# First pair of heads: TensorE order, VectorE order, the queue of the first Q load and eight more zero products

## What was changed

It changes only the start and pair 0. On TensorE eight zero products stand between the third and the fourth group of pair 0's scores, and pair 0's first two transpose units come before the first group of pair 1's scores, as in all other pairs. On VectorE the reciprocals of pair 0 stand between the maxima of its groups. The three loads of pair 0's Q are issued from ScalarE's queue, at the head of its list, and no longer from SyncE's.

```diff
+FILL_LATE = 8
...
             load_k(0, 0)
-            load_q(0, 0)
             load_weights(0)
             load_k(1, 1)
             load_q(1, 1)
...
+            for h in range(2):
+                half = slice(HD * h, HD * h + HD)
+                act.dma_start(qbd[0][half, :, half], qT[0, half, 0:NBOTH * BLOCK].rearrange("d (b q) -> d b q", b=NBOTH)).then_inc(q_in[0], 16)
+            act.dma_start(qd[0][:], qT[0, :, NBOTH * BLOCK:SEQ]).then_inc(q_in[0], 16)
             act.wait_ge(warm_zero, 2)
             act.activation(warm[:, 1:2], warm[:, 0:1], ACT.Exp)
...
             reciprocals(0, 0, 0)
-            for g in range(2, NG):
-                maxima(0, 0, g)
-            for s in range(1, NSUM):
-                reciprocals(0, 0, s)
+            maxima(0, 0, 2)
+            reciprocals(0, 0, 1)
+            maxima(0, 0, 3)
+            reciprocals(0, 0, 2)
...
             def pair(n, t):
-                if isinstance(n, int) and n == 0:
-
-                    scores_ready(n + 1, 1 - t)
-                    scores(n + 1, 1 - t, 0)
                 transposes(n, t, 0)
                 transposes(n, t, 1)
-                if not (isinstance(n, int) and n == 0):
-                    scores_ready(n + 1, 1 - t)
-                    scores(n + 1, 1 - t, 0)
+                scores_ready(n + 1, 1 - t)
+                scores(n + 1, 1 - t, 0)
                 transposes(n, t, 2)
...
-            for g in range(2, NG):
-                scores(0, 0, g)
+            scores(0, 0, 2)
+            for _ in range(FILL_LATE):
+                pe.matmul(psO[:, 1, 0:P], still[:], still[:], start=True, stop=True)
+            scores(0, 0, 3)
             pe.wait_ge(consts, NCONST)
             pe.wait_ge(zeroed, NZERO)
             pair(0, 0)
```

## What the kernel has to compute

```python
def _attn_ref(q, k, v):                      # q, k, v: 4 x 8 heads x 576 x 64
    scores = scale * np.matmul(q, k.transpose(0, 1, 3, 2))
    mask = block_i >= block_j                # blocks of 64 positions
    scores = np.where(mask, scores, -1000000000.0)
    scores = scores - np.max(scores, axis=-1, keepdims=True)
    attn = np.exp(scores)
    attn = attn / (np.sum(attn, axis=-1, keepdims=True) + 1e-09)
    return np.matmul(attn, v)

def _moe_ref(x, w1, w2, w3, w_out):          # x: 2304 x 512, F = 768
    h = np.maximum(np.maximum(x @ w1, x @ w2), x @ w3)
    return h @ w_out

def _moe2_ref(x, w_skip, w_gate, w1, w2):    # 8 experts, F = 1024
    do_compute = x @ w_skip > 0
    e_idx = np.argmax(x[do_compute] @ w_gate, axis=1)
    # rows with do_compute: x + softmax weight * (relu(x @ w1[e]) @ w2[e]); the others: x
```

## Where the time went without the edit

| | |
|---|---|
| time, median of 3 runs | 593.62 us (593.61 to 596.24) |
| the profiled execution's own time | 595.8 us |
| its span in the trace | 594.0 us |
| PE (TensorE) busy | 571.9 us, 96% of the span |
| DVE (VectorE) busy | 397.6 us, 67% |
| POOL (GpSimd) busy | 255.4 us, 43% |
| ACT (ScalarE) busy | 242.6 us, 41% |
| chain that ended last | PE 78%, ACT 6%, DVE 5%, issue 4%, DMA 4% |

### Profiler output for the unedited kernel

The page is one execution under the profiler, slowest core; times in us unless marked ns, Lnnn a source line. Parts: engine busy times, 40 slices in busy tenths (PEclk is TensorE's granted clock), DMA queues, the critical chain, the costliest instruction groups (busy, mean ns, idle before and its releaser), DMA issues.

```text
span 594.0 us, 11974 instructions
## 1 busy us (share of the span) xinstructions
PE 571.9 (96%) x3505; PEld 477.1 (80%) x3505; DVE 397.6 (67%) x1111; ACT 242.6 (41%) x612; POOL 255.4 (43%) x291
## 2 busy tenths in 40 slices
PE   7999999999999999999999999999999997999994
PEld 5666666666678999998998999899899975777772
DVE  4687787878772131884687377488549878488881
ACT  4576666757661221112112113111211452477661
POOL 3767767686761210221222023023113331288884
PEclk9999999999999999999999999999999999999997
DMA  5253534435313002002001100200101630799910
GB/s 169 66 153 88 149 109 127 131 108 151 88 45 140 33 1 106 2 1 81 27 0 37 71 0 0 106 0 0 71 36 45 248 116 4 295 411 417 379 37 19
DMA packets 32620, 60.39 MB, mean 102 GB/s; under 512 B 13821, under 2 KB 20093, under 8 KB 29392
## 3 DMA queue, kind: packets, MB, share of 16 engines
q1 hardware_dynamic: 30736, 57.61, 28.0%
q0 software_dynamic: 1856, 2.44, 1.3%
HBM read 50.36 MB, written 11.45 MB: 104 GB/s over the span
## 4 chain that ended last, share of the span: by engine, by line
PE 78%; ACT 6%; DVE 5%; issue 4%; DMA 4%; SPq 1%; DVEq 1%; POOL 0%; ACTq 0%; POOLq 0%
PE psS L1459 38%; PE psT L1504 8%; PE psO L1339 8%; PE psT L1360 7%; PE psS L1295 4%; PE psS L1504 4%; ACT prob L759 4%; PE psS L1306 4%; DVE wL L1151 2%; PE psT L1528 2%; DMA rows<-token_list 2%; DMA raw<-wexp 2%; DVE hid L1166 1%; PE psO L1386 1%; PE psS L1528 1%
## 5 line engine op out<-in xcount | busy, mean ns | idle before, releaser
L1459 PE MATMUL psS<-xsH,WH 128*128 128x384 f32 x432 | 146.0, 338 | 1.2 <-ACT m L825 1.2
L1459 PE MATMUL psS<-xsL,WH 128*128 128x384 f32 x432 | 144.7, 335 | 0.0
L1459 PE MATMUL psS<-xsH,WL 128*128 128x384 f32 x432 | 144.7, 335 | 0.0
L643 POOL TENSOR_TENSOR hL<-hmax,hH 128x384 fp32r<-128x384 f32 x36 | 43.2, 1201 | 210.0 <-ACT hH L829 200.3
L1030 DVE SCALAR_TENSOR_TENSOR dot_junk<-xo,w9b 128x512 bf16<-128x512 f32 x135 | 104.5, 830 | 0.1
L576 POOL TENSOR_SCALAR prob<-prob,rinv 128x576 f32<-128x576 f32 (+2 forms) x144 | 81.3, 582 | 36.5 <-DVE rinv L954 36.5
L959 DVE TENSOR_REDUCE nmax<-psS 128x1 f32<-128x576 f32 (+2 forms) x144 | 66.3, 507 | 25.4 <-PE psS L1295 20.4
L1459 PEld LDWEIGHTS psS<-xsH,WH 128*128 128x128 f32 x432 | 81.2, 188 | 1.6 <-ACT m L825 1.4
L1459 PEld LDWEIGHTS psS<-xsL,WH 128*128 128x128 f32 x432 | 81.2, 188 | 0.2
L1459 PEld LDWEIGHTS psS<-xsH,WL 128*128 128x128 f32 x432 | 81.1, 188 | 0.0
L759 ACT ACTIVATE prob<-psS,nmax 128x576 f32<-128x576 f32 (+2 forms) x144 | 76.6, 547 | 9.5 <-DVE nmax L959 9.5
(11 more groups left out here) (191 smaller groups left out, 894.7 us busy)
## 6 DMA issues: line engine op xcount, KB each, us to landing
raw<-wexp SPq DMA_DIRECT2D x24, 1024.0 KB, 9.9
wst<-wpack SPq DMA_DIRECT2D x16, 384.0 KB, 3.3
kraw<-kT SPq DMA_DIRECT2D x16, 288.0 KB, 3.2
out<-xo SPq DMA_DIRECT2D x18, 256.0 KB, 2.1
x_rows<-xo SPq DMA_DIRECT2D x18, 256.0 KB, 2.3
vd<-v_main SPq DMA_DIRECT2D x16, 256.0 KB, 3.0
qd<-qT SPq DMA_DIRECT2D x16, 192.0 KB, 2.6
w9b<-w SPq DMA_DIRECT2D x1, 2304.0 KB, 8.9
```

The source lines that it names most:

```text
L643: pool.tensor_tensor(hL[:, j, :], hmax[j % 2][:], f32(hH[:, j, :]), ALU.subtract).then_inc(h_lo, 1)
L1459: last = pe.matmul(psS[:, m, 0:TB], w_up(wb, m, kc, j), xb[:, kc, :], start=(kc == 0 and r == 0), stop=(kc == DC - 1 and r == 2))
```

## A guess before measuring

TensorE was taken to bound the start and all after it. Transposes of units 2 and 3 near 15.95 instead of 18.40 us save 2.4 us, almost whole at the end: 591.4 us, range 589.9 to 593.7.

## Timing with the edit

Run time stayed within half a per cent, up by 0.44%.

| | before | after |
|---|---|---|
| median of 20 runs | 594.34 us (593.05 to 596.67) | 597.19 us (596.05 to 598.52) |
| ratio after/before | | 1.0044, 95% interval 1.0033 to 1.0054 |
| the profiled execution: its own time, span | 595.8, 594.0 us | 597.63, 595.8 us |
| PE busy | 571.9 us, 96% | 571.3 us, 96% |

The change made the kernel slower, by 0.44%. The 20 times of before lie in two clusters, 14 from 593.05 to 594.89 us and 6 from 595.76 to 596.67; the profiled run of before (595.8) belongs to the upper one. The 20 times of after lie in one.

A forecast was written before the change was run, and what follows sets the result against it.

The forecast's parts named there:

- a Q over 1 us late and a falling clock together: Rival at the start: Q shares DMA engines with weights and K, clock falls too; about 594.5 us, no chance of its own.
- this move is neutral: Start: loading Q from ScalarE changes nothing, since 44 zero products lead into pair 0's scores until about 5.9 us.
- some tenths: Start: what a Q delayed by traffic could cost, in tenths of a microsecond.
- the gain of 2.4 us: Pair 0: transposes of units 2 and 3 start near 15.95 us instead of 18.40, which saves 2.4 us.
- a clock that was to stay up at pair 1's first scores: TensorE stays at 2.4 GHz, scores done about 15.4 us; if it falls (3 in 10), only 0.4 us saved.
- an earlier start of the next transposes: Transposes of units 2 and 3 start near 15.95 us, not 18.40, after VectorE's copy of unit 0.
- The loss and gain of the start do reach the end: Whole kernel: TensorE bounds all after the start, so pair 0's saving reaches the end almost whole.
- the forecast's reason, work in TensorE's gaps: Pair 0: eight zero products and seven transposes of units 0 and 1 fill TensorE's idle gaps, keeping 2.4 GHz.
- VectorE's copy of unit 0: Next link after the scores: held behind the last reciprocals, from about 15.2 us, 0.70 us long.

## Looking back

### Why the prediction was wrong

The forecast was 591.4 us, with 2% for a loss of over 0.5%. A loss stood in it only as a rival: a Q over 1 us late and a falling clock together, at about 594.5 us. Measured: 597.19 us, 2.85 us more than before.

**The main cause: moving the first Q load to ScalarE's queue made Q late.** Undoing that move alone, with the rest of the change kept, gives 593.21 us, ratio 0.9973 to the kernel before; making that move alone gives 597.53 us, ratio 1.0044, the ratio of the whole change. TensorE waited 2.9 us for Q, in a start-up stretch that had had no such wait, and the end moved with the start.

**The step that failed first: that this move is neutral, because TensorE's 44 zero products at the start cover Q's arrival, and that traffic could cost some tenths.** It is true that Q had been covered, until about 5.9 us. In the kernel before, its last load was issued at 2.67 us, ahead of the weights (timeline: start us, length us, queue), and landed 2.8 us later:

```profile
1.22 1.41 SPq L408 DMA_DIRECT2D qbd<-qT  x2
2.67 0.59 SPq L409 DMA_DIRECT2D qd<-qT  x1
3.31 0.44 SPq L419 DMA_DIRECT2D wst<-wpack  x1
```

```profile
qd<-qT SPq DMA_DIRECT2D x1, 192.0 KB, 2.8
```

But the move also let SyncE's queue run ahead with the first weights, pair 1's K and Q, and V. The timeline of the changed kernel:

```profile
0.77 1.41 ACTq L800 DMA_DIRECT2D qbd<-qT  x2
1.22 0.42 SPq L420 DMA_DIRECT2D wst<-wpack  x1
1.70 0.58 SPq L413 DMA_DIRECT2D kraw<-kT  x1
2.22 0.62 ACTq L801 DMA_DIRECT2D qd<-qT  x1
2.32 1.39 SPq L409 DMA_DIRECT2D qbd<-qT  x2
3.75 0.60 SPq L410 DMA_DIRECT2D qd<-qT  x1
4.39 0.58 SPq L416 DMA_DIRECT2D vd<-v_main  x1
...
```

Before, Q stood ahead of all these in one queue, behind the first K alone, and that order was its priority. Now 384 KB of weights and pair 1's 288 KB of K are issued ahead of Q's last 192 KB, and more right behind it. That load was issued 0.45 us earlier than before and took 6.4 us to land; with SyncE made to wait for it before it issued the rest, it took 3.0 us, and the kernel 592.90 us. So the traffic is the cause, and not ScalarE's queue; which of the other loads weighs most was not tested. The Trainium skill, page "DMA: Bandwidth & Descriptors", section "Queues, rings and completion order", says that SyncE's and ScalarE's rings lie on the same 16 DMA engines, and that each engine goes round the queues it has work for. The trace agrees with the sharing: the DMA engines were full, at 332 GB/s, from 6 to 8 us while Q was still out; the going round itself no view here shows. The forecast gave this some tenths of a microsecond without adding up the bytes.

**The late Q then cost the clock too.** TensorE stood idle from 5.91 to 8.76 us, and the granted clock fell; the first scores took 2.80 us on the chain, at a granted clock of 0.58 on average, where they took 1.54 and 1.57 us in two further profiled runs of the unchanged kernel. The forecast had a late Q and a falling clock together only in its rival, and put its price about 2.7 us too low.

**The step that failed second: the gain of 2.4 us, from a clock that was to stay up at pair 1's first scores and an earlier start of the next transposes, was counted against a run that was not typical.** The profiled run of before took 595.8 us, 2.2 us more than the 593.62 that the forecast subtracted from. In it the clock had fallen to 0.51 at pair 1's first scores, which took 3.15 us. Profiled twice more, the unchanged kernel took 593.47 and 594.64 us, had the clock at 1.00 there, and needed 1.71 us. The 20 times of before bear this out: 14 have a median of 593.9 us, the other 6 one of 596.4, and in the profiled run pair 0's V products start 2.4 us later than in the two others. So most runs had no such loss to win back. Against the profiled run the forecast gain does hold: with Q back on SyncE's queue the V products start 2.7 us ahead of it (1.65 us from the clock, 0.97 from the new order, by the table below). The warning stood in the times: the profiled execution's own time was near the top of the three.

**What the other parts gain can now be read off.** From the end of pair 0's first scores to the start of its V products, by the chain and the timeline, each worked out as a difference:

| kernel | first scores end | V products start | between |
|---|---|---|---|
| unchanged, clock fell (595.8 us) | 8.03 | 23.70 | 15.67 |
| unchanged, two further runs | 7.24, 7.29 | 21.26, 21.31 | 14.02 |
| only Q moved | 11.12 | 25.14 | 14.02 |
| only the eight zero products added | 7.38 | 21.40 | 14.02 |
| the whole change | 11.56 | 24.61 | 13.05 |
| the change, Q back on SyncE | 7.94 | 20.99 | 13.05 |
| the change, other loads wait for Q | 7.86 | 20.91 | 13.05 |

The new order of transposes and reciprocals, with the zero products, saves 0.97 us; the zero products alone neither save nor cost at full clock, so the saving takes the new order. That order without the zero products, and TensorE's part of it without VectorE's, were not run. The clock's fall cost 1.65 us in the profiled run that had it. The late Q moves the end of the first scores from between 7.2 and 8.0 us to 11.56, a loss of 3.5 to 4.3 us. Against a typical run of before this leaves 24.61 less 21.3, 3.3 us more at the V products; the measured medians differ by 2.85 us, and by 3.3 us if only the 14 lower times of before are taken.

**What was right, and how far.** The loss and gain of the start do reach the end: from the start of the V products to the end the eight profiled runs take 570.3 to 571.5 us, and the three of the unchanged kernel alone span that range.

The clock stayed at 1.00 at pair 1's first scores, as forecast. By itself this shows little, since it did so in two of the three profiles of the unchanged kernel, and with only Q moved. The times say more: with the rest of the change kept and Q in time, either back on SyncE's queue or with the other loads waiting for it, none of 20 runs is over 594.1 us, where 21 of 58 runs of the unchanged kernel are over 595.5. That fits the forecast's reason, work in TensorE's gaps; the clock itself was read in only one profile of each.

With Q back on SyncE's queue the transposes of units 2 and 3 start at 15.69 us, forecast 15.95. Part of this is luck: the unchanged kernel has them at 15.96 and 16.01 us when its clock stays up. VectorE's copy of unit 0 stands behind the last reciprocals, as forecast, and ends at 15.54 us. GpSimd's product behind the same reciprocals, which the forecast did not have in its path, is what the chain shows, 0.59 us long and ending at 15.56. The timeline and the chain of this run:

```profile
14.62 0.18 DVE L955 RECIPROCAL rinv<-sums_eps 128x4 f32<-128x4 f32 x1
14.85 0.69 DVE L966 COPY PT<-psT 128x512 f32<-128x512 f32 x1
```

```profile
14.97 0.59 POOL prob L577
```

**What stays open:** the last stage, with the experts' loads, differs by about 1 us between runs with equal starts (the two further runs of the unchanged kernel start the V products within 0.05 us of each other and end 1.17 us apart). The profiled run of the change lost 0.9 us there against the profiled run of before. It is also open why the kernel with only the eight zero products has a median of 594.87 us, about 1 us above the lower times of the unchanged kernel, though its profiled start is as early.

### What to carry to other kernels

A load that the first work waits for has its priority from its place in the queue. Before moving it to a second queue, list what the first queue will then issue earlier, and add up those bytes. A second queue gave another issuer here, and the DMA engines had little to spare for it: with one queue their share was 0.97 from 4 to 6 us. If both are wanted, let the bulk loads wait for the urgent one: one wait on its semaphore turned 597.19 us into 592.90. The window of the kernel before:

```profile
4.00:6.00 2.00, 2.00 (x19) 2.00 (x18) 0.00 (x0) 0.00 (x0) 1.56 (x9) 1.00 0.97 281
```

Before a gain is counted from a profile, compare the profiled execution's own time with the median. Here it lay 0.4% off, and the loss that the profile showed was not in the two other profiles; a second profile of the unchanged kernel would have said so before the forecast.

### What the hardware showed that was not expected

The same program, with the same order of work, had TensorE's clock fall to the 1.2 GHz level at 13.8 us in one profiled run and not in two others; it cost 1.65 us. Of the 58 runs of the unchanged kernel that were timed beside the others, 21 took over 595.5 us. That each of these had this fall was not profiled, but the mean clock over the whole run points that way: for 38 of the 58 it is on record, 0.989 to 0.994 in the 15 that took over 595.5 us and 0.994 to 0.997 in the other 23. The mean does not say where the clock fell.

TensorE had idled between the score groups in all three profiles, by the same 0.72, 0.39 and 0.88 us; what differed is when it came to them. The first scores ended at 8.03 us in the run where the clock fell, and at 7.24 and 7.29 us in the others. In that run they were slow themselves, with a longest product of 1.17 us against 0.67 (duration in ns, shortest, median, longest; first that run, then one of the others):

```profile
L1295 PE MATMUL psS<-kd,qbd x8: 221/276/1167, 5.7 to 7.7; 128*128 128x64 f32 x4, 128*128 128x512 f32 x2, 128*128 128x128 f32 x2
```

```profile
L1295 PE MATMUL psS<-kd,qbd x8: 219/275/667, 5.5 to 7.0; 128*128 128x64 f32 x4, 128*128 128x512 f32 x2, 128*128 128x128 f32 x2
```

Pair 1's first scores have the same eight shapes, and their longest product took 1.13 us where the clock was 0.51. So the first products of that run look like the 1.2 GHz level too, though the window view gives 1.00 there; in the first microseconds its clock is better checked against the products' lengths. The Trainium skill, page "TensorE: Matmul & The Clock Gate", "What's actually happening", says that the window in which the monitor behind the clock judges activity runs freely and does not restart with the kernel, so that the point of change differs from run to run. The three profiles agree with that.

With SyncE's other loads waiting, the load of Q from ScalarE's queue was nearly as quick as from SyncE's in the profiled run of before (3.0 us against 2.8), and the DMA engines' share from 4 to 6 us fell from 0.91 to 0.21 without any loss of time: the held loads were not needed that early. These are the windows of the changed kernel and of the kernel with that wait:

```profile
4.00:6.00 2.00, 1.91 (x18) 1.64 (x16) 0.00 (x0) 0.35 (x2) 1.82 (x9) 1.00 0.91 227
```

```profile
4.00:6.00 2.00, 2.00 (x19) 2.00 (x18) 0.00 (x0) 0.32 (x2) 1.55 (x9) 1.00 0.21 72
```
